# Sinkhorn rounds of a gate, laid on listed tiles of the first expert with none on the three tiles at a block seam

### What does this kernel compute?

```python
def _moe2_ref(x, w_gate, w1, w2):
    N, D = x.shape
    E = w_gate.shape[1]            # N=1536, D=320, E=8, F=1024
    logits = x @ w_gate
    logits = logits - logits.max()
    P = np.exp(logits)
    for _ in range(8):
        P /= P.sum(1, keepdims=True) + 1e-09
        P /= P.sum(0, keepdims=True) + 1e-09
        P *= N / E
    out = np.zeros((N, D), dtype=np.float32)
    for e in range(E):
        h = np.maximum(x @ w1[e], 0.0)
        ye = h @ w2[e]
        out += P[:, e:e + 1] * ye
    return out.astype(np.float32)
```

### What does the change do?

The slots are listed instead of counted. Before, the rows of round r are normed on tile 14 + r of the first expert (counted from 0 over its blocks), so on tiles 6 and 7 of block 1 and 0 to 5 of block 2, with the column sums and the columns one tile later. Now they are normed on tiles 4 to 7 of block 1 and 3 to 6 of block 2. The column sums stand on tiles 5, 6, 7 of block 1 and 2, 4, 5, 6, 7 of block 2; the exponential stands on tile 3 of block 1 (before on tile 5). The number and the order of the rounds are the same.

```diff
-    SINK_AT = 14
-    ROUNDS = 8
+    SINK_SLOTS = [(1, 4), (1, 5), (1, 6), (1, 7), (2, 3), (2, 4), (2, 5), (2, 6)]
+    SINK_EXP = (1, 3)
+    SUM_SLOTS = [(1, 5), (1, 6), (1, 7), (2, 2), (2, 4), (2, 5), (2, 6), (2, 7)]
+    ROUNDS = len(SINK_SLOTS)
...
-                    if tb * NF + f == SINK_AT - 1:
+                    if (tb, f) == SINK_EXP:
                         act.wait_ge(max_ok, 2)
                         act.activation(pg[:], pg[:], ACT.Exp, bias=gmax[:, 2:3]).then_inc(p_exp, 1)
...
-                    r = tb * NF + f - SINK_AT
-                    if r == 0:
+                    if (tb, f) == SINK_SLOTS[0]:
                         dve.wait_ge(p_exp, 1)
-                    if 1 <= r <= ROUNDS:
-                        norm_columns(r - 1)
-                    if 0 <= r < ROUNDS:
-                        norm_rows(r)
+                    if (tb, f) in SINK_SLOTS[1:]:
+                        norm_columns(SINK_SLOTS.index((tb, f)) - 1)
+                    if (tb, f) in SINK_SLOTS:
+                        norm_rows(SINK_SLOTS.index((tb, f)))
+                    if (tb, f) == (NTB - 1, NF - 1):
+                        norm_columns(ROUNDS - 1)
...
-                    r = tb * NF + f - SINK_AT - 1
-                    if f < NF and 0 <= r < ROUNDS:
-                        column_sums(r)
+                    if (tb, f) in SUM_SLOTS:
+                        column_sums(SUM_SLOTS.index((tb, f)))
```

### What does the profiler show before the change?

The page is one execution under the profiler, slowest core; times in us unless marked ns, Lnnn a source line. Parts: engine busy times, 40 slices in busy tenths (PEclk is TensorE's granted clock), DMA queues, the critical chain, the costliest instruction groups (busy, mean ns, idle before and its releaser), DMA issues.

```text
span 1005.3 us, 14926 instructions
## 1 busy us (share of the span) xinstructions
PE 978.7 (97%) x5397; PEld 864.4 (86%) x5408; DVE 411.3 (41%) x784; ACT 296.5 (29%) x553; POOL 72.6 (7%) x146
## 2 busy tenths in 40 slices
PE   7699999999999979999999999999999999999998
PEld 5689988888778869998899999989998999899887
DVE  4546755546543364234244233324423332442222
ACT  4456444434432321123122121212212121321111
POOL 4335200000000322000000000000000000000000
PEclk9989999999999999999999999999999999999999
DMA  9774300210030002003001200300210030000000
GB/s 115 164 107 61 115 1 1 67 48 1 1 115 1 1 23 94 1 0 115 1 0 32 83 1 0 115 0 0 64 51 0 0 115 0 0 0 0 26 26 26
DMA packets 68462, 39.47 MB, mean 39 GB/s; under 512 B 52496, under 2 KB 64560, under 8 KB 68432
## 3 DMA queue, kind: packets, MB, share of 16 engines
q1 hardware_dynamic: 68256, 38.98, 16.3%
q10 hardware_dynamic: 176, 0.10, 0.0%
HBM read 36.91 MB, written 1.97 MB: 39 GB/s over the span
## 4 chain that ended last, share of the span: by engine, by line
PE 93%; SPq 4%; DVE 1%; DMA 1%; issue 0%; ACT 0%; DVEq 0%
PE psA L1108 44%; PE psB L1146 11%; PE psB L1148 11%; PE psB L1147 11%; PE psB L1124 2%; PE psB L1126 2%; PE psB L1125 2%; PE psB L1026 2%; PE psA L1003 1%; PE psB L1131 1%; PE psB L1130 1%; PE psA L996 1%; PE psB L1013 1%; SPq L288 1%; PE psB L1038 1%; SPq L328 1%
## 5 line engine op out<-in xcount | busy, mean ns | idle before, releaser
L659 ACT ACTIVATE gh<-psA 128x512 fp32r<-128x512 f32 x192 | 114.9, 598 | 538.1 <-PE psA L1108 538.1
L885 DVE SCALAR_TENSOR_TENSOR gl<-psA,gh 128x512 fp32r<-128x512 f32 x192 | 132.9, 692 | 340.9 <-ACT gh L659 340.7
L1146 PE MATMUL psB<-w2s,gh 128*128 128x320 f32 x768 | 237.6, 309 | 0.0
L1147 PE MATMUL psB<-w2s,gh 128*128 128x320 f32 x768 | 237.3, 309 | 0.0
L1148 PE MATMUL psB<-w2s,gl 128*128 128x320 f32 x768 | 237.2, 309 | 0.0
L1108 PE MATMUL psA<-xh,w1h 128*128 (+1 forms) x480 | 190.5, 397 | 0.0
L1108 PE MATMUL psA<-xl,w1h 128*128 (+1 forms) x480 | 189.8, 395 | 0.0
L1108 PE MATMUL psA<-xh,w1l 128*128 (+1 forms) x480 | 189.1, 394 | 0.0
L1147 PEld LDWEIGHTS psB<-w2s,gh 128*128 128x128 f32 x768 | 144.3, 188 | 5.5
L1146 PEld LDWEIGHTS psB<-w2s,gh 128*128 128x128 f32 x768 | 144.2, 188 | 5.1
L1148 PEld LDWEIGHTS psB<-w2s,gl 128*128 128x128 f32 x768 | 144.4, 188 | 0.0
(11 more groups left out here) (150 smaller groups left out, 878.6 us busy)
## 6 DMA issues: line engine op xcount, KB each, us to landing
raw<-in_moe_w_dram SPq DMA_DIRECT2D x16, 640.0 KB, 8.3
raw<-in_moe_w_dram SPq DMA_DIRECT2D x8, 1024.0 KB, 5.3
raw<-in_moe_w_dram SPq DMA_DIRECT2D x16, 256.0 KB, 6.1
raw<-in_moe_w_out_dram SPq DMA_DIRECT2D x4, 640.0 KB, 9.3
raw<-in_moe_w_in_dram SPq DMA_DIRECT2D x2, 1024.0 KB, 6.0
qs<-in_q_dram SPq DMA_DIRECT2D x12, 160.0 KB, 3.3
ks<-in_k_dram SPq DMA_DIRECT2D x12, 160.0 KB, 4.0
vz<-in_v_dram SPq DMA_DIRECT2D x24, 80.0 KB, 3.8
```

Of the source, the lines that this page charges most:

```text
L659: act.activation(gh[:, f % RING, :], h_ps[:, f % HB, :], ACT.Relu).then_inc(ghi_ok, 1)
L885: dve.scalar_tensor_tensor(out=gl[:, f % RING, :], in0=h_ps[:, f % HB, :], scalar=0.0, in1=gh[:, f % RING, :].bitcast(F32), op0=ALU.max, o ...
L1146: pe.matmul(bank, gh[:, slot, cols], W2S[par][:, f, 0, :], start=first, stop=False)
L1147: pe.matmul(bank, gh[:, slot, cols], W2S[par][:, f, 1, :], start=False, stop=False)
```

### What were the times without the change?

| what | value |
|---|---|
| median of 3 runs | 1006.07 us (1004.85 to 1007.33) |
| the profiled execution | 1007.05 us |
| its span on the chip | 1005.3 us |
| TensorE matmul busy | 978.7 us (97%) |
| VectorE / ScalarE / GpSimd busy | 411.3 / 296.5 / 72.6 us |
| chain that ended last | PE 93%, SP queue 4%, DVE 1%, DMA 1% |

### Faster or slower?

Run time went down by 0.76%.

The changed kernel takes 998.59 us (median; 997.99 to 999.11) against 1006.24 us before: 7.65 us less, a ratio of 0.9924 with a 95% interval of 0.9908 to 0.9939. The span of the profiled execution falls from 1005.3 to 997.4 us.

What follows compares the result with a forecast made beforehand. TensorE was taken to bound the kernel where the change acts. The two blocks give 7.4 us, an estimated 0.4 us of waiting comes back, net gain 7.0 us: 999.1 us, in a range of 996.9 to 1001.7.

Steps and rivals of the forecast that it cites:

- the waits lie at the seam: Start of block 2, first expert: TensorE waits 5.1 us for rows not yet normed; the change takes those waits away.
- The reason given: First three tiles of block 2 have no output product, so TensorE soon reaches a column sum whose rows are not normed.
- The price of eight column sums at 0.2 us each: Blocks 1 and 2: the eight column sums stay, each costing TensorE about 0.2 us.
- The forecast for both blocks: Blocks 1 and 2 with eight sums take 59.3 us against 66.7 before, 7.4 us less.
- The clock: Blocks 1 and 2: some 2 us of the 7.4 us gain is TensorE's clock that falls after the waits.
- The 0.4 us of waiting for the round on the fourth tile of the third block: Tile 3 of block 2: GpSimd still prepares weights, slowing small VectorE steps; TensorE may wait an estimated 0.4 us.
- The exponential two tiles earlier: ScalarE, block 1: it waits for the maximum at 336.7 us; the next hidden tile comes at 339, so it fits.

### Why was the prediction right?

**The main cause.** TensorE works through its list in order, and on the first three tiles of a block it has no output product to do, so a tile there lasts 1.82 us. A Sinkhorn round takes VectorE about 2 us and, beside GpSimd's weight preparation, up to 4.2 us. When a round is normed on such a tile, TensorE reaches its column sum, one tile later, before the rows are done, and stands still: 3.45 us for the round on the first of the three tiles and 1.68 us for that on the third. The change takes the rounds off these three tiles: TensorE's idle time in the second and third token block of the first expert falls from 5.13 us to none, its work in them from 61.55 to 59.35 us, mostly because its clock no longer falls behind the long wait, and the two blocks get 7.33 us shorter; the whole kernel gets 7.65 us shorter by the medians.

**That the waits lie at the seam, the three short tiles at the start of the third block, and that leaving these tiles empty removes them: right.** Starting the rounds two tiles earlier without the gap left the time at 1005.77 us (ratio 0.9999, 0.9989 to 1.0009), with the 3.45 us wait unchanged. Putting one single round back on the seam of the changed kernel cost 5.9 us (1004.46 us). The reason given, that these tiles have no output product, covers part of the wait of 3.45 us. It does not cover that of 1.68 us: this column sum stood on the fourth tile, behind an output product, and waited for a round that GpSimd had slowed. In the kernel before with GpSimd's weight preparation there cut to almost nothing (1002.11 us), 1.28 us of the first wait were left and the second was gone.

**The price of eight column sums at 0.2 us each: right.** The second block took 29.03 us with one sum and 29.43 with three. The forecast for both blocks was 59.3 us, and 59.35 was measured. (Its sum as written, 2 x 28.8 + 8 x 0.2, gives 59.2; with the unrounded 28.83 it gives 59.3.)

**The clock: right in kind, a little large.** Some 2 us of the gain were put down to it. TensorE's work shrank by 2.20 us, and 1.6 to 1.7 of them are the clock: the column sum and the eight matmuls behind the long wait took 3.75 us before and take 2.08 now, and with GpSimd's work cut the same way, where two shorter waits were left and the clock did not fall, TensorE worked 59.96 us in the two blocks, 1.6 less than the 61.55 before. The other 0.6 us came with the waits themselves. The lower clock came behind waits of 3.45 us (granted 0.54 in the following 3.75 us) and not behind a wait of 1.28 us (granted 1.00 in the following 2.68 us, same cut).

**The 0.4 us of waiting for the round on the fourth tile of the third block: mis-sized, it is 0.** The prediction gave no working for it. The company of GpSimd is real there, but it slows two VectorE steps of that round. On the first tile, in the kernel before, it had slowed four:

```profile
360.54 0.95 DVE L912 TENSOR_SCALAR csum<-csum 128x8 f32<-128x8 f32 x1
...
361.75 0.64 DVE L914 SCALAR_TENSOR_TENSOR pg<-pg,csum 128x96 f32<-128x96 f32 x1
...
362.71 0.83 DVE L898 TENSOR_SCALAR rs<-rs 128x12 f32<-128x12 f32 x1
...
363.84 0.60 DVE L900 TENSOR_TENSOR pg<-pg,rs 128x96 f32<-128x96 f32 x1
```

This is the timeline of VectorE in the changed kernel, that round, from the column step to the normed rows:

```profile
365.75 0.25 DVE L913 TENSOR_REDUCE csum<-psA 128x8 f32<-128x96 f32 x1
366.03 0.97 DVE L914 TENSOR_SCALAR csum<-csum 128x8 f32<-128x8 f32 x1
367.03 0.20 DVE L915 RECIPROCAL csum<-csum 128x8 f32<-128x8 f32 x1
367.27 0.65 DVE L916 SCALAR_TENSOR_TENSOR pg<-pg,csum 128x96 f32<-128x96 f32 x1
367.95 0.25 DVE L899 TENSOR_REDUCE rs<-pg 128x12 f32<-128x96 f32 x1
368.24 0.17 DVE L900 TENSOR_SCALAR rs<-rs 128x12 f32<-128x12 f32 x1
368.45 0.23 DVE L901 RECIPROCAL rs<-rs 128x12 f32<-128x12 f32 x1
368.71 0.26 DVE L902 TENSOR_TENSOR pg<-pg,rs 128x96 f32<-128x96 f32 x1
```

And GpSimd beside it, same kernel:

```profile
365.95 1.02 POOL L297 TENSOR_TENSOR w1l<-raw,w1h 128x384 fp32r<-128x384 f32 x1 [0.21 <-ACT w2s L555]
366.92 0.88 POOL L305 TENSOR_TENSOR w2s<-raw,w2s 128x320 fp32r<-128x320 f32 x1
```

The add that takes 0.17 us alone starts at 366.03, inside GpSimd's subtraction, and ends at 367.00, just as that one does (366.97); the product of 0.26 us starts inside GpSimd's second subtraction (to 367.80) and takes 0.65. GpSimd ends its last piece at 367.8 and the four row steps run free. The rows are done at 368.97, and TensorE comes to their column sum only at 369.69: 0.7 us to spare; with GpSimd's company cut there, the two blocks took 59.34 us, no less. The Trainium skill ("SBUF — State Buffer", section "Who interferes with whom") has VectorE and GpSimd share a pair of ports by an exclusive lock, so that of two instructions that need it the later waits out the other whole; the trace agrees, since the two slowed steps end 0.03 and 0.12 us after GpSimd's instruction, and GpSimd's own are not longer than elsewhere (1.02 and 0.88 us).

**What the prediction left out: how much of the old wait was that contention.** It treated GpSimd's company as a cost of the new place alone. With GpSimd's work beside the seam cut to almost nothing, the kernel before took 1002.11 us, some 4 to 4.5 us less than with it, and the changed kernel 998.68 us, no less than with it (998.59). So the change gains by two things at once. A tile at the seam is too short for a round even when VectorE is undisturbed: the two blocks then take 61.58 us against 59.34, 2.2 us more (3.4 by the medians, of four executions each). And the seam is also where GpSimd disturbs VectorE, which doubles the round (2.0 to 4.2 us) and makes the wait long enough for the clock to fall, 5.1 us in the two blocks.

**The exponential two tiles earlier: right, it fits.** The maximum came at 335.8 us, ScalarE waited 0.45 us for it, and stood idle for another 1.43 us before its next hidden tile. In the four runs with the early exponential the maximum came between 335.1 and 337.4 us, and at the latest of them ScalarE still stood idle for 0.91 us before its next hidden tile. How far the maximum could move before that wait reaches TensorE was not tried.

### What carries over to other kernels?

Small dependent work woven between the tiles of a saturated engine makes it wait wherever the tiles in between are shorter than the work takes to answer: look for the short tiles (here the three without an output product) and leave them empty. Price a wait of the saturated engine by its idle time and by the work behind it, since the clock may fall: one round on a short tile cost 3.45 us of waiting and 1.85 us of slower work. And look at what runs beside the small steps: contention that cost nothing behind long tiles here was more than half of the loss on the short ones.

### What did the runs show of the hardware?

The lower clock does not have to begin with the first matmul after a wait. With one round put back on the seam, TensorE's timeline behind the 3.45 us wait reads:

```profile
367.70 0.39 PE L1111 MATMUL psA<-xh,w1l 128*128 128x512 f32 x1
367.93 0.39 PE L1111 MATMUL psA<-xl,w1h 128*128 128x512 f32 x1
368.16 0.46 PE L1111 MATMUL psA<-xh,w1h 128*128 128x512 f32 x1
368.42 0.63 PE L1111 MATMUL psA<-xh,w1l 128*128 128x512 f32 x1
```

The first hidden matmuls run at full speed (0.39 us each, 0.23 us apart); from 368.4 us they take 0.63 us and stand 0.43 us apart, and so go on until about 371.7. In the kernel before, with a wait of the same length, the slow stretch began with the first matmuls after it (granted clock 0.54 from 364.50 to 368.25). With the rounds two tiles earlier and no gap, the lower clock was there before the wait of 3.45 us was over (the windows of the wait and of the stretch behind it, granted clock 0.78 and 0.50):

```profile
360.16:363.61 3.45, 0.01 (x1) 0.01 (x1) 3.21 (x8) 1.35 (x3) 3.03 (x4) 0.78 0.00 0
363.61:367.62 4.01, 4.01 (x11) 3.24 (x12) 2.47 (x9) 0.00 (x0) 0.00 (x0) 0.50 0.00 0
```

Of VectorE's small steps only some are held up by GpSimd: the add of a constant (0.17 us, up to 1.05 over these runs) and the two products (0.26 us, up to 1.00), while the reductions stay at 0.24 to 0.26 us and the reciprocals at 0.20 to 0.23, also where they ran inside one of GpSimd's instructions.
